# An attention and two mixture layers in one kernel: a weight's low part in two instructions, the first pair's sums by kind, and gate steps at other products

### What is the reference?

```python
logits = x @ w_gate
logits = logits - logits.max()
P = np.exp(logits)
for _ in range(8):
    P /= P.sum(1, keepdims=True) + 1e-09
    P /= P.sum(0, keepdims=True) + 1e-09
    P *= N / E
out = np.zeros((N, D), dtype=np.float32)     # N = 2304, D = 512, E = 8
for e in range(E):
    h = np.maximum(x @ w1[e], 0.0)           # w1[e]: 512 x 1024
    ye = h @ w2[e]                           # w2[e]: 1024 x 512
    out += P[:, e:e + 1] * ye
```

### Which lines change?

Four things are changed. GpSimd makes T3's low part in two instructions of half the columns, each with its own semaphore, and TensorE waits for the second before T3's third block. In the very first pair VectorE makes all sums of one kind for both halves before the next kind. The next pair's first layer, which stood in one piece ahead of S1 in the first pair, is put one half ahead of S1 and one behind. The gate's maximum, its share, its exponential and the rounds are at other products. Every semaphore count that follows from the new order is changed with it.

```diff
+    FIRST_MADE = (2, 4, 8, 7)
+    FIRST_PLAIN_READ, FIRST_HALF_READ = (5, 7), (6, 8)
-    GATES_AT, MAX_AT, SHARE_AT, EXP_AT = (0, 1), (0, 2), (0, 4), (1, 0)
-    ROUND_AT = [(1, 4), (2, 1), (2, 4), (3, 2), (4, 0), (5, 0), (6, 0), (7, 0)]
+    GATES_AT, MAX_AT, SHARE_AT, EXP_AT = (0, 1), (0, 4), (1, 0), (1, 2)
+    ROUND_AT = [(2, 0), (2, 4), (3, 2), (4, 0), (4, 4), (5, 2), (6, 0), (7, 0)]
...
+                if e > 1:
+                    sp.wait_ge(t3_rest_ready, e - 1)
...
                     if not first and p == 0:
                         weight_lo(e, parity, B22)
-                        weight_lo(e, parity, T3)
+                        pool.wait_ge(t_hi_ready, PRODUCTS * (e + 1))
+                        for half, done in ((slice(0, HF // 2), t_lo_ready), (slice(HF // 2, HF), t3_rest_ready)):
+                            pool.tensor_tensor(t_place(parity, T3, 1)[:, half, :], t_source(w2_rows, T3)[:, half, :],
+                                               t_place(parity, T3, 0)[:, half, :].bitcast(F32), ALU.subtract).then_inc(done, 1)
...
                             pe.wait_ge(a2_lo_ready, 2 * n + s - 1)
-                            pe.wait_ge(s_sum_ready, 8 * n + 4 * s - 4)
+                            pe.wait_ge(s_sum_ready, 8 * n + 4 * s - 4 if n > 1 else FIRST_HALF_READ[s])
...
                 for f in range(HF):
+                    if e and p == 0 and k == S3 and f == HF // 2:
+                        pe.wait_ge(t3_rest_ready, e)
...
-                        if ahead and at == (2 if first and p == 0 else 0):
+                        if first and p == 0 and at in (2, 3):
+                            hidden(e1, p1, parity1, at - 2, n1, before)
+                        if ahead and at == 0 and not (first and p == 0):
                             for s in range(2):
                                 hidden(e1, p1, parity1, s, n1, before)
...
-                act.wait_ge(s_sum_ready, 8 * n + 4 + (1, 2, 4, 3)[i])
+                act.wait_ge(s_sum_ready, 8 * n + 4 + (1, 2, 4, 3)[i] if n else FIRST_MADE[i])
...
+            def first_sums():
+
+                for s in range(2):
+                    dve.wait_ge(a2_copied, s + 1)
+                    dve.scalar_tensor_tensor(out=s_sum[:, 0, 2 * s:2 * s + 2, :], in0=first_half(s)[:, :, 1, :], scalar=0.0,
+                                             in1=a_plain[:, s, 0, :, :], op0=ALU.max, op1=ALU.add).then_inc(s_sum_ready, 1)
+                for s in range(2):
+                    dve.wait_ge(a11_copied, s + 1)
+                    dve.wait_ge(s_sum_ready, s + 1)
+                    dve.scalar_tensor_tensor(out=s_sum[:, 1, 2 * s:2 * s + 2, :], in0=first_half(s)[:, :, 0, :], scalar=0.0,
+                                             in1=s_sum[:, 0, 2 * s:2 * s + 2, :], op0=ALU.max, op1=ALU.subtract).then_inc(s_sum_ready, 1)
+                for s in range(2):
+                    dve.scalar_tensor_tensor(out=s_sum[:, 3, 2 * s:2 * s + 2, :], in0=first_half(s)[:, :, 1, :], scalar=0.0,
+                                             in1=a_plain[:, s, 1, :, :], op0=ALU.max, op1=ALU.subtract).then_inc(s_sum_ready, 1)
+                    dve.wait_ge(s_sum_ready, s + 3)
+                    dve.scalar_tensor_tensor(out=s_sum[:, 2, 2 * s:2 * s + 2, :], in0=second_half(s)[:, :, 0, :], scalar=0.0,
+                                             in1=s_sum[:, 1, 2 * s:2 * s + 2, :], op0=ALU.max, op1=ALU.add).then_inc(s_sum_ready, 1)
...
             for s in range(2):
                 a2_low(0, 0, s)
-            for s in range(2):
-                sums_first(0, 0, s, 0)
-                sums_second(0, 0, s, 0)
+            first_sums()
```

More of the change, by code:

```diff
@@ L133, in attention_then_two_moes @@
     DOUBLE = (B11, B21, T1)
+    assert MADE_ORDER[-1] == T3
+    FIRST_MADE = (2, 4, 8, 7)
+    FIRST_PLAIN_READ, FIRST_HALF_READ = (5, 7), (6, 8)
     PHASE = 112
-    GATES_AT, MAX_AT, SHARE_AT, EXP_AT = (0, 1), (0, 2), (0, 4), (1, 0)
-    ROUND_AT = [(1, 4), (2, 1), (2, 4), (3, 2), (4, 0), (5, 0), (6, 0), (7, 0)]
+    GATES_AT, MAX_AT, SHARE_AT, EXP_AT = (0, 1), (0, 4), (1, 0), (1, 2)
+    ROUND_AT = [(2, 0), (2, 4), (3, 2), (4, 0), (4, 4), (5, 2), (6, 0), (7, 0)]
     assert all(k in FRESH for _, k in [GATES_AT, MAX_AT, SHARE_AT, EXP_AT] + ROUND_AT)
@@ L335, in attention_then_two_moes @@
         t_hi_ready = sem("t_hi_ready")
+        t3_rest_ready = sem("t3_rest_ready")
         t_lo_ready = sem("t_lo_ready")
@@ L1117, in relu_halves @@
                 if before:
-                    act.wait_ge(s_sum_ready, 8 * n + 4 * s - 8 + 3)
+                    act.wait_ge(s_sum_ready, 8 * n + 4 * s - 8 + 3 if n > 1 else FIRST_PLAIN_READ[s])
                 act.activation(a2[:, slot, 0, blocks_f, :, :].rearrange("p f t c -> p (f t c)"), bank[4 + 2 * s][:, :], ACT.Relu)
@@ L1200, in expert @@
                     relu_halves(n1, (parity1 + p1) % 2, 1, before)
+                    if first and p == SHARE_AT[0]:
+                        act.wait_ge(gate_vec, 4)
+                        act.wait_ge(eps_ready, 2)
+                        act.activation(gates[:, 0:TILES, 0:GATES], gates[:, 0:TILES, 0:GATES], ACT.Exp, bias=one_stat[:, 2:3])\
+                           .then_inc(gate_act, 1)
                     if not first and p == 0:
@@ L1209, in expert @@
                     sum_hi(n1, 1, before)
[L1210 to L1215, removed]
                     scale_acc(scaled[1:2])
```

### What does the profiler show before the change?

One profiled execution on the slowest core, in us unless ns is written; L12 is line 12 of the kernel. 1 busy time (PEld: TensorE's weight loads), 2 busy tenths in 40 slices (PEclk: granted clock), 3 DMA queues, 4 the chain that ended last, 5 costly groups with the idle time before them and its releaser, 6 DMA issues.

```text
span 972.5 us, 25642 instructions
## 1 busy us (share of the span) xinstructions
PE 949.5 (98%) x9736; PEld 891.2 (92%) x9736; DVE 727.8 (75%) x2023; ACT 563.4 (58%) x1372; POOL 616.0 (63%) x563
## 2 busy tenths in 40 slices
PE   6999999899999999999999999999999999999998
PEld 5777755699999999999999999999999999999998
DVE  7777757488877787778777876787678767876775
ACT  5777624445677666556655665566556655665442
POOL 5545420245877497749774977497749774977453
PEclk9999999999999999999999999999999999999999
DMA  6788889502002200220022002200220022001111
GB/s 205 248 299 292 289 297 405 210 4 85 1 2 88 88 1 1 88 88 2 1 88 88 2 1 88 88 2 1 88 88 2 1 88 88 1 1 44 44 45 65
DMA packets 36968, 87.70 MB, mean 90 GB/s; under 512 B 3056, under 2 KB 3056, under 8 KB 36848
## 3 DMA queue, kind: packets, MB, share of 16 engines
q1 hardware_dynamic: 36848, 86.07, 24.5%
HBM read 81.35 MB, written 4.72 MB: 88 GB/s over the span
## 4 chain that ended last, share of the span: by engine, by line
PE 84%; DVE 7%; ACT 4%; issue 2%; DMA 2%; POOL 1%; SPq 0%; ACTq 0%; DVEq 0%
PE bank L980 22%; PE bank L982 21%; PE bank L984 21%; PE bank L940 7%; PE bank L867 2%; PE bank L656 2%; ACT scores L1045 2%; PE bank L923 2%; PE bank L704 1%; PE bank L645 1%; DMA late_raw<-slot_w_in 1%; DVE acc L1587 1%; PE bank L689 1%; DVE s_sum L1515 1%; PE bank L714 1%
## 5 line engine op out<-in xcount | busy, mean ns | idle before, releaser
L573 POOL TENSOR_TENSOR s_split<-s_sum,s_split 128x512 fp32r<-128x512 f32 x288 | 367.3, 1297 | 190.7 <-ACT s_split L1133 188.1
L1587 DVE SCALAR_TENSOR_TENSOR acc<-bank,gate_now,acc 128x256 f32<-128x256 f32 x441 | 222.6, 515 | 147.1 <-PE bank L984 146.3
L1133 ACT ACTIVATE s_split<-s_sum 128x512 fp32r<-128x512 f32 x288 | 181.5, 632 | 254.0 <-DVE s_sum L1498 138.9
L980 PE MATMUL bank<-t_split,s_split 128*128 128x256 f32 x1008 | 280.9, 279 | 3.4 <-DVE acc L1587 3.2
L984 PE MATMUL bank<-t_split,s_split 128*128 128x256 f32 x1008 | 278.9, 277 | 0.0
L982 PE MATMUL bank<-t_split,s_split 128*128 128x256 f32 x1008 | 278.9, 277 | 0.0
L980 PEld LDWEIGHTS bank<-t_split,s_split 128*128 128x128 f32 x1008 | 189.2, 188 | 8.3 <-DVE acc L1587 4.4
L984 PEld LDWEIGHTS bank<-t_split,s_split 128*128 128x128 f32 x1008 | 189.6, 188 | 0.0
L982 PEld LDWEIGHTS bank<-t_split,s_split 128*128 128x128 f32 x1008 | 189.3, 188 | 0.0
L980 PE MATMUL bank<-t_split,a 128*128 128x256 f32 x576 | 161.0, 279 | 0.3 <-DVE acc L1581 0.3
L982 PE MATMUL bank<-t_split,a 128*128 128x256 f32 x576 | 159.6, 277 | 0.0
(11 more groups left out here) (225 smaller groups left out, 1972.7 us busy)
## 6 DMA issues: line engine op xcount, KB each, us to landing
raw<-big_w_in SPq DMA_DIRECT2D x14, 2048.0 KB, 8.2
mid_raw<-slot_w_in SPq DMA_DIRECT2D x8, 1024.0 KB, 8.1
early_raw<-slot_w_in SPq DMA_DIRECT2D x8, 1024.0 KB, 9.8
ring_raw<-slot_w_in SPq DMA_DIRECT2D x7, 1024.0 KB, 5.8
late_raw<-slot_w_in SPq DMA_DIRECT2D x6, 1024.0 KB, 7.9
q_ring<-q_tiles SPq DMA_DIRECT2D x18, 256.0 KB, 5.8
k_ring<-k_tiles SPq DMA_DIRECT2D x18, 256.0 KB, 6.0
out_rows<-acc SPq DMA_DIRECT2D x18, 256.0 KB, 2.0
```

Source lines behind the costliest of these rows:

```text
L573: pool.tensor_tensor(s_split[:, i, 1, :, :], s_sum[:, i, :, :], s_split[:, i, 0, :, :].bitcast(F32), ALU.subtract)\
L980: pe.matmul(to, left[:, 0, f, :], t_place(parity, k, 0)[:, f, :], start=(f == 0 and k in FRESH), stop=False, skip_group_check=k not in FRESH)
L1133: act.activation(s_split[:, i, 0, :, :], s_sum[:, i, :, :], ACT.Copy).then_inc(s_hi_ready, 1)
L1587: done = dve.scalar_tensor_tensor(out=to, in0=got, scalar=gate, in1=to, op0=ALU.mult, op1=ALU.add)
```

### What were the times without the change?

| what | value |
|---|---|
| median of 3 runs | 976.07 us (974.44 to 977.17) |
| the profiled execution | 974.27 us, its span 972.5 us |
| TensorE matmul busy | 949.5 us, 98% of the span |
| VectorE busy | 727.8 us, 75% |
| GpSimd busy | 616.0 us, 63% |
| ScalarE busy | 563.4 us, 58% |
| TensorE's part of the chain that ended last | 84% |

### Faster or slower?

Change in run time: -0.42%.

| | before | after |
|---|---|---|
| median | 976.19 us (974.44 to 977.17) | 972.0 us (970.85 to 972.93) |
| ratio to before, 95% interval | | 0.9958 (0.9947 to 0.997) |
| profiled execution, its span | 974.27 us, 972.5 us | 970.85 us, 969.1 us |
| TensorE matmul busy | 949.5 us | 949.4 us |
| GpSimd busy | 616.0 us | 617.3 us |

The kernel is faster by 4.2 us at the medians. TensorE does the same 9736 matmuls in the same busy time, so the gain is idle time that went.

The account below looks back on a forecast made before the run. TensorE was taken to bound everything the change touches, so only its idle time counts. T3's low part 3.9, first pair 1.0 and gate rounds 0.4 sum to 5.3 us off 976.1: 970.8 us, between 968.5 and 973.8.

Parts of the forecast that it names:

- T3's low part: At T3's product in seven experts: of 0.65 us lost each time, two half instructions give back 0.55 us, 3.9 us.
- The first pair: In the first pair, sums made by kind bring S1's low part 1.1 us sooner; S1 starts near 189.7, gain 1.0 us.
- the 0.3 us for six sums: In the first pair, the first half of the first layer may now wait 0.3 us for six sums.
- The gate rounds: Two visible waits at the gate rounds cost 0.5 us; rounds spread wider give back perhaps 0.4 us.
- the other side: Two gate rounds in pair 4 delay VectorE and GpSimd's lows; second-half wait gives nothing back; ends at 978 us; slower 0.03.

### Why was the prediction right on the whole and wrong in two of its terms?

The forecast was 970.8 us, 5.3 us less; 972.0 us were measured, 4.2 us less.

**The main cause: T3's low part.** T3 is one of the right-hand operands that are made from w2, and GpSimd makes its low part last. Once in each of the seven later experts TensorE stood still until the whole low part was there; with two instructions and two semaphores it starts on the first half. The forecast had read the seven waits so, against the profile's own label, and put the return at 0.55 us a time, 3.9 us. With the two instructions alone on the kernel before, the time fell to 971.46 us from 975.51 us, and the traces show seven steps of 0.55 to 0.61 us; in the changed kernel the seven gave 3.91 us. With all of the change but these two instructions, the time was 975.88 us: the gain was gone.

How the 3.9 us comes about was right in kind: the second half ends 0.1 us after the whole one did, the product starts 0.7 us ahead of that, and it reaches the second half at its seventh matmul. That the size fits so closely is in part luck. The forecast had 0.65 us lost each time and 0.1 us of it kept. From start to start, the product was late by 0.70 us in expert 1, by 0.56 to 0.58 us in the next five and by 0.84 us in the last, 4.4 us in all. After the change 0.12 us is left in expert 1 and 0.26 us in expert 7, and in the five between the whole loss came back.

The price of dividing the instruction stayed small: two halves took 2.56 us against 2.41 us for a whole one. The Trainium skill, in "GPSIMD Engine Reference", section "Elementwise — side-by-side cycle accounting", names two software dispatch hops per instruction among what GpSimd pays besides the elements. By that, one more instruction costs something even when the elements stay the same; this trace agrees, at 0.15 us.

**The first pair: 1.0 us forecast, 0.43 us found.** The forecast was that sums made kind by kind let S1, the first product with a sum on its left side, start about 1 us sooner. That came: S1's start was 1.30 us earlier, and the first layer's wait fell from 0.74 us to 0.33 us, the 0.3 us for six sums that had been named. The step that failed is the sizing of the term: I counted the start of S1 as the gain, less only a little, although half of the first layer and the matmuls of the gate's maximum were only put behind it and not removed. By the start of the next product, S2, with half of the first layer ahead of it, 0.44 us had gone back, and 0.43 us more by the start of pair 1, ahead of which the gate's share now has its matmul. What remains, 0.43 us, is about what the first layer's wait lost, 0.74 - 0.33 = 0.41 us: only idle time that went was gained. It also isn't a gain of this order alone: with all gate steps at their old places, S1 waited 0.74 us for the maximum and the pair lost 0.15 us.

**The gate rounds: 0.4 us forecast as a gain, 0.8 us found as a loss.** The forecast was that rounds spread wider would give back most of two visible waits, 0.5 us together. One of them, 0.32 us ahead of pair 2, went (pairs are counted from 0), and the lead over the kernel before grew from 0.43 us at pair 1 to 0.72 us at pair 4. The other stands at the sixth product of pair 3, in the kernel before:

```profile
231.41 0.38 PE L980 MATMUL bank<-t_split,s_split 128*128 128x256 f32 x1 [0.17 <-DVE acc L1581]
```

The round at the third product of pair 3 has the same place before and after, and this wait stayed at 0.17 us: the forecast counted on a wait whose round was not moved. The new round at the third product of pair 5 brought the same wait of 0.17 us at the sixth product there. All six traces have such a wait in each pair with a round at its third product, and in no other pair. The larger loss is that pair 4 now has two rounds. Each holds VectorE for 1.9 us ahead of the step that frees a bank, and TensorE waited 0.61 us ahead of pair 5 in the profile's count. From pair 4 to pair 6 the kernel lost 1.14 us, and from pair 1 to pair 7 0.82 us.

This is the way by which the forecast had said that the time could end on the other side. Its first half, VectorE falling behind what three banks cover, came; GpSimd's low parts did not slip, and the two halves of T3 gave their full gain. With the eight rounds alone put back, pairs 4 and 5 lost nothing, but TensorE then waited 0.9 us in pair 1 for the exponential's column sums, which had stayed late.

**A part that no term held.** 0.35 us were lost in pair 7 of the first expert, where TensorE did not wait but its matmuls followed each other at a wider spacing (1.30 us instead of 1.25 us for the twelve of a product). That the change is the cause isn't shown.

The forecast stayed within its range because its main term was right and large. The other two terms were forecast at +1.4 us together and came to -0.4 us.

So 3.91 + 0.43 - 0.82 - 0.35 = 3.17 us from the first product to the end, which is what the two traces give when they are put side by side. The two profiled executions differ by 3.4 us, of which 0.26 us lies ahead of the first product (it started at 185.66 and at 185.40), where the change does nothing; over the six kernels' traces that start lies anywhere from 185.05 to 186.09. The medians' 4.2 us has an interval from 2.9 to 5.2 us (0.9970 and 0.9947 of 976.19 us) and holds the 3.2. The changed kernel with only the rounds put back (971.41 us), with all gate steps put back (971.06 us), and the kernel before with T3's two instructions alone (971.46 us) have overlapping intervals with it. That the rest of the change costs something is seen in the steps of single traces, and weakly in the 975.88 us against 975.51 us of the kernel without T3's two instructions; the medians alone can't show it.

### What carries over to other kernels?

Where a consumer uses an operand in parts, cut the producer's last instruction before the wait and give each part its own semaphore: each time, the gain is about the wait, or about the time that the consumer works on the first part (six matmuls here, 0.68 us) less the delay of the last part (0.1 us here), whichever is less. Check whether the second part ends before the consumer comes to it. When work is moved past a critical product, count the gain behind all of the moved work and not at that product's start. Small steps on a busy engine belong where its additions aren't what frees the next bank, and far enough behind the step that feeds them: here a first round two products behind the exponential stalled TensorE for 0.9 us, and one four products behind did not. Look at how much else that engine has in the pair before a second one is put there. Before a wait is counted as a gain, look whether the step that causes it is moved at all.

### What did the runs show of the hardware?

**Two spacings.** A run of product matmuls has one of two spacings. In pair 7 of the first expert the twelve matmuls of each product after the first span 1.25 us from first start to last in the kernel before, in that with T3's two instructions alone and in the changed one with all gate steps put back. They span 1.30 us in the changed kernel, in that with only the rounds put back and in that with T3's low part in one instruction. The granted clock is 1.00 in both. Rows of the first product, the kernel before and then the changed one:

```profile
270.01 0.28 PE L980 MATMUL bank<-t_split,a 128*128 128x256 f32 x1
270.12 0.28 PE L982 MATMUL bank<-t_split,a 128*128 128x256 f32 x1
270.23 0.28 PE L984 MATMUL bank<-t_split,a 128*128 128x256 f32 x1
270.35 0.28 PE L980 MATMUL bank<-t_split,a 128*128 128x256 f32 x1
```

```profile
270.14 0.28 PE L992 MATMUL bank<-t_split,a 128*128 128x256 f32 x1
270.25 0.28 PE L994 MATMUL bank<-t_split,a 128*128 128x256 f32 x1
270.37 0.28 PE L996 MATMUL bank<-t_split,a 128*128 128x256 f32 x1
270.49 0.28 PE L992 MATMUL bank<-t_split,a 128*128 128x256 f32 x1
```

Three steps take 0.34 us in one and 0.35 us in the other, and over the pair this gives 10.58 us against 10.93 us. The Trainium skill, in "TensorE: Matmul & The Clock Gate", section "Back-to-back issue gap", gives 262 cycles for 256 columns as the isolated gap of one matmul, by an estimate from it 0.109 us at 2.4 GHz; the faster of the two spacings, 0.113 us, lies near that. In pair 7 the slow spacing stands in the three kernels with the new places of maximum, share and exponential and in none of the others. But it isn't shown that these places cause it. The slow spacing is in every kernel somewhere: the kernel before has it in four products of pair 4 and three of pair 6. The kernel with T3's two instructions alone, which does the same work in the first expert, has it in four products of pair 5 and four of pair 6, and in none of pair 4. In the later experts it is at the same places in all six kernels, three products of pair 2 in each of experts 1 to 6. What sets the spacing stays open, and with it the 0.35 us.

**A wait under the wrong name.** The profile's name for what ended a wait was wrong in all seven cases: it gave VectorE's addition. In expert 1 of the kernel before, the addition that frees the product's bank is this one, and it ended at 297.54, 1.66 us before the product started at 299.20:

```profile
297.07 0.47 DVE L1587 SCALAR_TENSOR_TENSOR acc<-bank,gate_now,acc 128x256 f32<-128x256 f32 x1
```

GpSimd's subtraction ended 0.10 us ahead of the start, at 299.10, and it is 0.10 us in each of the seven experts, while the addition that the product needs ended 1.5 to 1.7 us ahead. The check that a reader can make without a run is to look for the instruction of any engine that ended about 0.1 us ahead of the late start, and then in the code whether the waiting instruction needs it.

TensorE's wait for the second half stands ahead of the third block's first matmul, high x high, which doesn't read the low part; the second matmul does. So that wait could stand one matmul later. No run here tried it.
